# Two gated MLPs behind a per-token mixing: a weight block dealt in steps of four, and two start-up tasks reordered

## The diff under test

The inner columns of the first MLP are dealt out anew: inside a block of 512 columns, step f takes every fourth column, beginning with column f % 4, where it took 128 columns in a row. So the raw weights are read by the two splits at a step of four elements, and written as before. The rows of `w_out1` go with them: partition p of a block holds four consecutive rows (3 KB) where it held four rows that lie 128 rows apart (768 bytes each). On ScalarE the high parts of steps 4 to 7 are made in steps 1 and 2 of tile 0 where they were made in steps 0 and 1. On GpSimd the low part of step 4 is made after tile 1's taps, where it was made ahead of them.

```diff
-        wo1_v = w_out1.rearrange("(f p) d -> p f d", p=P)
+        wo1_v = w_out1.rearrange("(c p f) d -> p c f d", p=P, f=CH)
...
-                sp.dma_start(wo1_raw(c), wo1_v[:, c * CH:(c + 1) * CH, :]).then_inc(w1_in[c], 16)
+                sp.dma_start(wo1_raw(c), wo1_v[:, c, :, :]).then_inc(w1_in[c], 16)
...
-                nc.gpsimd.tensor_tensor(w1l[:, c, :, cols], w1_raw(c)[:, :, cols], w1h[:, c, :, cols],
+                nc.gpsimd.tensor_tensor(w1l[:, c, :, cols], w1_raw(c)[:, :, f % CH::CH], w1h[:, c, :, cols],
                                         ALU.subtract).then_inc(w1_lo, 1)
...
             split_wo1_lo(0)
-            split_w1_lo(CH)
             pool.wait_ge(att, ATT_OPS + 4)
...
             two_taps(1, shared_next, (TAPS - 2, TAPS - 1))
-            for f in range(CH + 1, F1):
+            for f in range(CH, F1):
                 split_w1_lo(f)
...
-                nc.scalar.activation(w1h[:, c, :, cols], w1_raw(c)[:, :, cols], ACT.Copy).then_inc(w1_hi, 1)
+                nc.scalar.activation(w1h[:, c, :, cols], w1_raw(c)[:, :, f % CH::CH], ACT.Copy).then_inc(w1_hi, 1)
...
-            step1(0, 0, 0, extra=lambda: (split_w1_hi(4), split_w1_hi(5)))
-            step1(0, 0, 1, extra=lambda: (split_w1_hi(6), split_w1_hi(7)))
-            step1(0, 0, 2)
+            step1(0, 0, 0)
+            step1(0, 0, 1, extra=lambda: (split_w1_hi(4), split_w1_hi(5)))
+            step1(0, 0, 2, extra=lambda: (split_w1_hi(6), split_w1_hi(7)))
```

## The program it belongs to

```python
# x: (2, 4096, 192); weight_gen: (2, 4096, 8 heads, 7 taps)
w = softmax(weight_gen, axis=-1)                    # 7 taps per token and head
y = einsum('bshk,bskhg->bshg', w, last_7_tokens(x)) # causal, zeros ahead of each sequence
gate = 1 / (1 + exp(-(y @ w_gate)))                 # w_gate, w_val: (192, 1536)
y = (gate * (y @ w_val)) @ w_out                    # w_out: (1536, 192)
h = y @ w_in                                        # w_in: (192, 2048)
out = (h * cos(h)) @ w_out2                         # w_out2: (2048, 192)
```

## The kernel as it stood

| | |
|---|---|
| time, median of 3 runs | 1212.11 us (1211.23 to 1212.38) |
| the profiled execution's own time | 1212.2 us |
| span of the profile | 1209.5 us |
| PE busy | 1190.0 us (98%) |
| DVE, ACT, POOL busy | 905.1, 744.0, 379.0 us |
| chain that ended last | PE 96%, DVE 3% |
| mean busy share of the DMA engines, first 60 us | 54% |

### One profiled run, no edit

One profiled execution on the slowest core, in us unless ns is written; L12 is line 12 of the kernel. 1 busy time (PEld: TensorE's weight loads), 2 busy tenths in 40 slices (PEclk: granted clock), 3 DMA queues, 4 the chain that ended last, 5 costly groups with the idle time before them and its releaser, 6 DMA issues.

```text
span 1209.5 us, 28405 instructions
## 1 busy us (share of the span) xinstructions
PE 1190.0 (98%) x10792; PEld 1019.7 (84%) x10792; DVE 905.1 (75%) x1392; ACT 744.0 (62%) x1283; POOL 379.0 (31%) x308
## 2 busy tenths in 40 slices
PE   5999999999999999999999999999999999999998
PEld 4798898888888899988888888888888888888886
DVE  8988898888888888888757666666666666666665
ACT  4444555444444445444568777777777777777776
POOL 6600000000000000000035555555555655555564
PEclk9999999999999999999999999999999999999999
DMA  8314221122202221121412212211222222022200
GB/s 222 99 41 115 83 86 40 72 59 85 84 27 78 65 85 52 59 59 52 134 51 79 67 53 65 65 51 27 65 65 53 64 65 60 21 62 65 65 2 27
DMA packets 29159, 80.62 MB, mean 67 GB/s; under 512 B 2500, under 2 KB 17474, under 8 KB 28992
## 3 DMA queue, kind: packets, MB, share of 16 engines
q1 hardware_dynamic: 29120, 80.08, 22.6%
HBM read 49.40 MB, written 18.87 MB: 56 GB/s over the span
## 4 chain that ended last, share of the span: by engine, by line
PE 96%; DVE 3%; issue 0%; DMA 0%; ACT 0%; ACTq 0%; DVEq 0%
PE up L1003 53%; PE acc L1007 42%; DVE gl L777 1%; PE up L1075 1%; PE up L1085 1%; DMA tapw<-in_weight_gen_dram 0%; DVE hid L786 0%; DVE acc L936 0%; DVE mixed L673 0%; DVE tap_b L932 0%; DVE tap_a L932 0%; DVE y_a L910 0%; DVE mixed L951 0%; DVE acc L932 0%; DVE mixed L703 0%
## 5 line engine op out<-in xcount | busy, mean ns | idle before, releaser
L414 POOL TENSOR_TENSOR gl<-hid,gh 128x512 fp32r<-128x512 f32 x252 | 321.6, 1298 | 231.3 <-ACT gh L543 231.3
L834 DVE SCALAR_TENSOR_TENSOR tapw<-up,tapw 128x512 f32<-128x512 f32 x256 | 166.1, 686 | 103.5 <-ACT tapw L536 103.5
L1003 PE MATMUL up<-xS,w1h 64*128 64x512 f32 x1152 | 236.1, 387 | 1.3 <-DVE mixed L673 1.3
L842 DVE TENSOR_TENSOR hid<-tapw,up 128x512 f32<-128x512 f32 x256 | 164.4, 684 | 79.7 <-ACT tapw L550 79.4
L536 ACT ACTIVATE tapw<-up 128x512 int32<-128x512 f32 x256 | 139.1, 595 | 133.1 <-PE up L1003 133.0
L497 ACT ACTIVATE hid<-up 128x512 f32<-128x512 f32 x192 | 114.8, 598 | 167.8 <-PE up L1003 167.8
L510 ACT ACTIVATE gh<-hid 128x512 fp32r<-128x512 f32 x192 | 121.5, 633 | 138.3 <-DVE hid L786 137.8
L1007 PE MATMUL acc<-gh,wo 64*128 64x512 f32 x1152 | 200.3, 389 | 0.6 <-DVE gl L777 0.6
L1003 PE MATMUL up<-xT,w1h 64*128 64x512 f32 x1152 | 199.3, 387 | 1.5 <-DVE hid L786 1.1
L407 POOL TENSOR_TENSOR w2l<-raw,w2h 128x384 fp32r<-128x384 f32 x8 | 8.1, 1014 | 563.8 <-ACT w2h L437 563.8
L786 DVE TENSOR_TENSOR hid<-hid,up 128x512 f32<-128x512 f32 x192 | 131.3, 684 | 66.7 <-ACT hid L497 65.8
(11 more groups left out here) (127 smaller groups left out, 1968.2 us busy)
## 6 DMA issues: line engine op xcount, KB each, us to landing
xs<-in_x_dram SPq DMA_DIRECT2D x14, 960.0 KB
first_mlp_out<-outs SPq DMA_DIRECT2D x16, 768.0 KB, 3.3
xT<-first_mlp_out SPq DMA_DIRECT2D x16, 768.0 KB, 4.9
xS<-first_mlp_out SPq DMA_DIRECT2D x32, 384.0 KB, 6.9
xS<-xT SPq DMA_DIRECT2D x30, 384.0 KB, 4.9
out_dram<-outs SPq DMA_DIRECT2D x16, 384.0 KB, 2.6
raw<-in_moe_w_in_dram SPq DMA_DIRECT2D x16, 96.0 KB, 3.1
xs<-in_moe_w_out_dram SPq DMA_DIRECT2D x1, 1536.0 KB, 9.9
```

The costliest lines, as they stand in the source:

```text
L414: nc.gpsimd.tensor_tensor(gl[:, r, :], hid[:, r, :], gh[:, r, :], ALU.subtract).then_inc(lo2, 1)
L834: nc.vector.scalar_tensor_tensor(fracs[:, r % 2, h, :], banks_of(r)[:, h, :], QUARTER, turns[:, h, :], op0=ALU.add, op1=ALU.subtract).then ...
L842: nc.vector.tensor_tensor(two(hid, r)[:, h, :], fracs[:, r % 2, h, :], banks_of(r)[:, h, :], ALU.mult).then_inc(prod2_done, 1)
L1003: return nc.tensor.matmul(up[:, bank, :], w[low][rows, k, cols], x_part[rows, u, part, :], start=n == 0, stop=n == PASSES - 1)
```

## Timing with the edit

The edit hardly moved the run time (+0.19%).

The changed kernel took 1214.25 us (median of 13 runs, 1212.38 to 1215.91) against 1211.47 us for the kernel before in the same runs: a ratio of 1.0019 with a 95% interval of 1.0012 to 1.0026. It is slower by about 2.5 us, where about 1 us of gain was forecast. The profiled execution took 1214.24 us, with a span of 1212.4 us.

What follows compares the result with a forecast made beforehand. TensorE, busy 98% of the span, was taken to set the time. Gains and the new wait before step 8 nearly cancel or meet its wait for tile 1's mixing, about 1 us sooner: 1211.1 us, range 1209.6 to 1212.6 us.

Steps and rivals of the forecast that it cites:

- the sum: The forecast's total over the first 50 us, while tile 0 fills the pipeline: about 1 us gained, giving 1211.1 us.
- the way to a slower kernel: GpSimd's strided splits at twice 1.02 us: TensorE would wait some 5 us for a low part, time about 1216 us.
- the wait in step 8: TensorE's up products wait 1.3 us for tile 1's mixing by VectorE; forecast to end about 1 us sooner.
- the sigmoid of step 1: On ScalarE at 26.56 us, after a transfer wait and two splits; forecast about 1 us sooner with splits a step later.
- the wait of 0.57 us ahead of step 3: TensorE idle early in tile 0; forecast to go because ScalarE's sigmoid and VectorE's product come about 1 us sooner.
- the two waits around step 5: TensorE idle 0.58 and 0.57 us; forecast to close, returning 1.15 us, since VectorE is ahead.
- The new wait at step 4: TensorE waits about 1.2 us for GpSimd's low part, now made after the taps; nearly cancels a 1.15 us gain.
- let block 1 land sooner: The 3 KB rows should speed this weight transfer, but no wait on the path is then left on it.

## Afterwards

### Why the prediction was wrong

The forecast was a gain of about 1 us; the kernel became slower, 1214.25 against 1211.47 us. **The main cause is the reads of the raw weights at a step of four elements**: with plain reads put back, and all else as changed, the kernel took 1209.95 us, 4.3 us less. The dealing alone, in the old order of the work, took 1214.26 us, all of the loss.

The step that failed is that the sum took those reads to cost nothing. They were named only as the way to a slower kernel, for GpSimd alone, at twice 1.02 us a split and 1216 us. On GpSimd a split that nothing held up took 1.19 instead of 1.00 us. ScalarE, which was not thought of, paid more: 0.89 us a split instead of 0.51 us. That became 4.3 us in three pieces:

- *VectorE begins later, 0.8 us.* ScalarE's first four splits stand ahead of the copies that turn (transpose) tile 0, and took 3.30 us where they took 1.76 us. VectorE's run of work, which ends with the mixing of tile 1, begins 0.81 us later than with plain reads.
- *VectorE's run is longer, 1.8 us.* It took 22.84 instead of 21.08 us. Beside GpSimd's longer splits VectorE's instructions with both inputs in SBUF wait longer: a low part of the hidden product took 1.70 instead of 1.51 us, while the product that reads PSUM took 0.68 us throughout. The Trainium skill, page "SBUF — State Buffer", section "Who interferes with whom", has it that a VectorE instruction with two SBUF inputs contends with a GpSimd instruction that reads SBUF; the trace agrees. But GpSimd's reads are not all of this piece: with them alone at a step of four the run took 21.63 us, with ScalarE's alone 21.85 us. How the two engines share it is not shown.
- *TensorE's clock, 1.6 us.* TensorE waits in step 8 for that mixing, and in the profiled execution the wait reached 2.00 us. Behind it the granted clock was 0.50, 1.2 GHz, for over 3 us. With extra matmuls put into the wait the clock stayed at 1.00 and the kernel took 1212.70 us, 1.55 us less. Nine of the changed kernel's 13 runs, at 1214.00 us and more, show a mean clock of 0.998; the four at 1212.38 to 1213.61 us show 0.999 or 1.000. By these means the clock does not seem to fall in every execution.

The pieces are worked out from rows (0.81 and 1.76 us from the two kernels' timelines, 1.55 us from the run with extra matmuls) and make 4.1 of the 4.3 us. They do not simply add up from engine to engine. With ScalarE's reads alone at a step of four tile 1 was mixed 1.11 us later than with plain reads and the kernel took 1211.11 us, 1.14 us more; with GpSimd's alone it was mixed 2.15 us later and the kernel took 1212.18 us, 2.2 us more; with both, 2.57 us later, with the clock's fall on top. (These times of mixing are counted from TensorE's first transposes, which begin at 17.38 to 17.87 us in all eight profiles.) With either alone the wait in step 8 was under 1 us in the profile, and the clock stayed up.

What the forecast said of the new order held in direction. Moving the splits a step later was to bring the sigmoid of step 1 about 1 us sooner and so to remove the wait of 0.57 us ahead of step 3, and, with the taps sooner, to close the two waits around step 5 (0.58 and 0.57 us). With the order alone the sigmoid came at 25.71 instead of 26.56 us; in the changed kernel it came no sooner, at 26.70 us, but all three waits are gone there too. The new wait at step 4 was put at 1.2 us and is 1.45 us with plain reads, 1.67 us as changed. That the order is worth about 1 us was too low: the order alone took 1209.97 us against 1211.56 us, 1.6 us less. VectorE's run did not only begin about 1 us sooner, it also became 0.54 us shorter (21.10 us with the order alone, 21.64 us before). Beside the strided reads this gain is lost: the changed kernel and the one with the dealing alone took the same time, 1214.25 and 1214.26 us. That the 3 KB rows bring nothing on the path held: 1209.95 us with them and 1209.97 us without. They were to let block 1 land sooner, and the `w_out` transfers did so by little: from issue to landing the longest of the three took 11.0 to 11.5 us in the six kernels with 3 KB rows, 11.7 and 11.9 us in the two with rows of 768 bytes; with plain reads and the new order the median is 9.4 us with 3 KB rows and 10.0 us without.

### What to carry to other kernels

Before a layout is changed so that a transfer gets longer rows, ask which instructions then read the data at a step, and price each of those engines, not only the one that looks busiest; here transfers that were on no path got longer rows, and reads that were on it became slower. Where the path runs through an engine that is busy almost without a break (VectorE up to the mixing of tile 1), look for whatever makes it begin later or lengthens its instructions, also on another engine: here the kernel's time followed the time of the mixing to within 0.1 us (1.14 us for 1.11 us, 2.2 us for 2.15 us) as long as the clock stayed up. And when TensorE's wait grows, look at the granted clock in the microseconds behind it: here the wait grew by 0.74 us, and the clock behind it cost 1.55 us.

### What the runs showed of the hardware

- ScalarE's copy of 128x384 float32 at a step of four elements took 874 to 916 ns, in a row 506 to 526 ns: a factor of 1.74 by the medians. GpSimd's subtraction with one of its two inputs at that step took 1.19 against 1.00 us. The Trainium skill, page "GPSIMD Engine Reference", section "7. Performance pitfalls for Q7 kernels", gives about half as much again for each element read at steps over 8 bytes; here the whole instruction paid about 20%.
- In the profiled executions waits of 1.26 us (before, in step 8), 1.67 us (changed, at step 4) and 1.83 us (plain reads on GpSimd alone, at step 4) left TensorE's clock at 1.00; both waits of 2.00 us (changed, and the dealing alone) were followed by half clock for over 3 us, and filling 1.66 us of one of them with matmuls kept the clock up. It does not seem to be the same in every execution: a mean clock of 0.998 stands in nine of 13 runs of the changed kernel, in five of 11 with the dealing alone, in three of 11 with plain reads on GpSimd alone, and in no run of the other kernels, which show 0.999 or 1.000.
- VectorE's copies of 64x512 within SBUF took 0.42 us, and 1.33 and 1.49 us beside GpSimd's strided splits (plain reads on ScalarE alone).
